# Attention with a cluster mask and two mixer layers: another order of steps between the preparation and the first pair of heads

## What was changed

The first transposes of the centroids and their parts come before the second pair's queries. The scores of tile 0 come before the last transposes of k, and its exponential and the transposes of its probabilities (`TILE`) among the last similarities. The scores of tiles 1 to 3 stand between the mask rows, and the last `BACK` comes behind them. The third group's `BACK`, `BEST`, `EQ` and `FIRST` come later, as does the last `FIRST`. The similarities use two banks of `front` and no longer four; the third bank of probability transposes and the bank of the product with V change places, and with them the mixers' `hid` banks. The transfers of the first pair's one-hot rows are issued before its last four rows and its second V. `high`, `low` and the transposes move into functions that the preparation calls too; `high` and `low` do what they did.

```diff
+EARLY_S = 4
 def pair_steps(first, last):
-        if t + 2 < TPP or not last:
+        if (t + 2 < TPP or not last) and not (first and t + 2 < EARLY_S):
             steps.append(("S", t + 2, 0))
...
-        steps += [("AV", G - 1, p) for p in before] + [("T", t, 0)] + [("AV", G - 1, p) for p in after]
+        own = [] if first and t == 0 else [("T", t, 0)]
+        steps += [("AV", G - 1, p) for p in before] + own + [("AV", G - 1, p) for p in after]
...
-        t_bank = [back[0][:, 0:BANK], back[0][:, BANK:2 * BANK], back[1][:, 0:BANK]]
-        av_bank = back[1][:, BANK:BANK + GW]
+        t_bank = [back[0][:, 0:BANK], back[0][:, BANK:2 * BANK], back[1][:, BANK:2 * BANK]]
+        av_bank = back[1][:, 0:GW]
...
-        pe_steps = T_order[0:2] + [("CENT", 0, 0)]
+        pe_steps = T_order[0:1] + [("CENT", 0, 0)] + T_order[1:2]
         for n in range(len(T_order) - 2):
             pe_steps += [T_order[n + 2], sim_order[n]]
-            if n > 0 and n % 4 == 0:
+            if n in (4, 8):
                 pe_steps += [("BACK", n // 4 - 1, 0)]
...
-        pe_steps += [sims[LAST][2], ("OH", 0, 0), sims[LAST][3], ("OH", 0, 1), ("S", 0, 0), ("S", 1, 0), ("BACK", LAST, 0)]
+        pe_steps.insert(pe_steps.index(T_order[-1]), ("S", 0, 0))
+        pe_steps += [("BACK", LAST - 1, 0), sims[LAST][2], sims[LAST][3], ("TILE", 0, 0), ("S", 1, 0), ("OH", 0, 0),
+                     ("S", 2, 0), ("OH", 0, 1), ("S", 3, 0), ("BACK", LAST, 0)]
...
-        def sim_place(i, u):
+        def sim_place(u):
 
-            at = BANK * (2 * (i % 2) + u)
+            at = BANK * (2 + u)
             return front[:, at:at + GW]
...
-        dve_steps = T_order[0:2] + [("CENT", 0, 0)] + T_order[2:7]
-        for i in range(LAST):
+        dve_steps = T_order[0:1] + [("CENT", 0, 0)] + T_order[1:7]
+        for i in range(LAST - 1):
             low = T_order[4 * i + 7:4 * i + 11]
             dve_steps += [("BEST", i, 0), ("EQ", i, 0)] + low[0:2] + [("FIRST", i, 0)] + low[2:4]
-        dve_steps += [("MAX", 0, 0), ("MAX", 1, 0), ("BEST", LAST, 0), ("EQ", LAST, 0)]
+        dve_steps += [("MAX", 0, 0), T_order[-1], ("BEST", LAST - 1, 0), ("EQ", LAST - 1, 0), ("TILE", 0, 0), ("MAX", 1, 0),
+                      ("MAX", 2, 0), ("FIRST", LAST - 1, 0), ("MAX", 3, 0), ("BEST", LAST, 0), ("EQ", LAST, 0)]
...
-            for row in range(2 * PAIRS, 24):
+            for row in range(2 * PAIRS, 20):
                 head_row(0, row // 12, row % 12)
             head_v(0, 0)
-            head_v(0, 1)
             for u in range(2):
                 sp.wait_ge(ohq_copied, u + 1)
...
+            for row in range(20, 24):
+                head_row(0, row // 12, row % 12)
+            head_v(0, 1)
...
# ScalarE
                 elif kind == "OH":
                     act.wait_ge(oh_tr, u + 1)
                     mask_rows(u, ohT[u], place[kind, i, u][:, 0:S]).then_inc(oh_copied, 1)
+                    exp(0, u + 1)
+                elif (kind, i) == ("BACK", LAST - 1):
+                    exp(0, 0)
+                elif kind == "TILE":
+                    for half in range(2):
+                        high(0, 0, half)
...
-            exp(0, 0)
...
-                    if t + 1 < TPP or not last_pair:
+                    if (t + 1 < TPP or not last_pair) and not (first_pair and t < 2):
                         exp(g, t + 1)
...
# VectorE
-                    if t + 2 < TPP or not last_pair:
+                    if (t + 2 < TPP or not last_pair) and not (first_pair and t + 2 < EARLY_S):
                         rowmax(g, t + 2)
...
-                    low(t, 0)
-                    low(t, 1)
-                    if first_pair and t == 0:
+                    for half in range(0 if first_pair and t == 0 else 2):
+                        low(g, t, half)
+                    if first_pair and t == 1:
                         first_link(LAST)
...
# TensorE, transposes of a tile
+            def transpose_tile(g, n):
+
+                if g is 0 and n == 0:
+                    place_free("TILE", 0, 0)
+                elif g is 0 and n == 1:
+                    pe.wait_ge(oh_copied, 2)
+                elif g is 0 and n == 2:
+                    pe.wait_ge(oh_eq, LAST + 1)
+                pe.wait_ge(exp_done, g * TPP + n + 1)
...
# TensorE, preparation
-                            wait(pe, oh_eq, i - 1)
+                        if i > 0:
+                            pe.wait_ge(sim_copied, 2 * (i - 1) + u + 1)
...
-                    if i == LAST:
-                        pe.wait_ge(oh_copied, 1)
+                    if i == 1:
+                        pe.wait_ge(oh_eq, 1)
+                    elif i == LAST - 1:
+                        place_free(kind, i, u)
+                    elif i == LAST:
+                        pe.wait_ge(oh_copied, 2)
...
# TensorE, first pair
-                        if first_pair and n == 0:
-                            pe.wait_ge(oh_copied, 2)
-                        if first_pair and n == 1:
-                            pe.wait_ge(oh_eq, LAST + 1)
...
+                        transpose_tile(g, n)
                         if first_pair and n in (2, 3):
                             onehot_piece(2 * n - 4)
...
# mixers
-        acc, hid = bank[0:NT], bank[NT:]
+        acc, hid = bank[0:NT], bank[:NT - 1:-1]
```

More of the change, by code:

```diff
@@ L111, in attention @@
         front = ctx.enter_context(nc.psum_tensor("front", [P, 4 * BANK], F32))
-        back = [ctx.enter_context(nc.psum_tensor(f"back{i}", [P, 2 * BANK], F32)) for i in range(2)]
+        backs = ctx.enter_context(nc.psum_tensor("back", [P, 4 * BANK], F32))
+        back = [backs[:, 2 * BANK * i:2 * BANK * (i + 1)] for i in range(2)]
         s_slot = [front[:, 2 * BANK * i:2 * BANK * i + S] for i in range(2)]
-        t_bank = [back[0][:, 0:BANK], back[0][:, BANK:2 * BANK], back[1][:, 0:BANK]]
-        av_bank = back[1][:, BANK:BANK + GW]
+        t_bank = [back[0][:, 0:BANK], back[0][:, BANK:2 * BANK], back[1][:, BANK:2 * BANK]]
+        av_bank = back[1][:, 0:GW]
         HT = NT // 2
@@ L232, in attention @@
         in_front = ("T", 0, 1)
-        back_steps = [step for step in pe_steps if step[0] in ("T", "OHQ", "OH") and step != in_front]
+        back_steps = [step for step in pe_steps if step != in_front and (
+            step[0] in ("T", "OHQ", "OH", "TILE") or step == ("BACK", LAST - 1, 0))]
         place = {step: back[n % 2] for n, step in enumerate(back_steps)}
-        place[in_front] = front[:, 2 * BANK:4 * BANK]
-        assert place["OH", 0, 0] is back[1]
-        def sim_place(i, u):
-            at = BANK * (2 * (i % 2) + u)
+        place[in_front] = front[:, 0:2 * BANK]
@@ L241, in sim_place @@
+        assert place["TILE", 0, 0] is back[0] and place["OH", 0, 0] is back[1]
+        def sim_place(u):
+            at = BANK * (2 + u)
             return front[:, at:at + GW]
         def sim_back(i):
-            return front[:, 2 * BANK * (i % 2):2 * BANK * (i % 2) + 2 * BANK] if i < LAST else back[1][:, :]
-        dve_steps = T_order[0:2] + [("CENT", 0, 0)] + T_order[2:7]
-        for i in range(LAST):
+            if i < LAST - 1:
+                whole = front[:, 0:2 * BANK].rearrange("p (n x) -> p n x", n=2)
+            elif i < LAST:
+                whole = place["BACK", i, 0].rearrange("p (n x) -> p n x", n=2)
+            else:
+                whole = backs[:, BANK:3 * BANK].rearrange("p (n x) -> p n x", n=2)
+            return whole[:, :, 0:SIMS]
@@ L263, in centroid_blocks @@
                 yield (c_blk[own, w, :, :].rearrange("p r (s y) -> p r s y", s=4)[:, :, :, at:at + C],
-                       front[own, 0:P].rearrange("p (r s c) -> p r s c", s=4, c=C))
+                       front[own, 2 * BANK:2 * BANK + P].rearrange("p (r s c) -> p r s c", s=4, c=C))
         def centroids_of(w, head):
@@ L488, in mask_rows, with high @@
                 return nc.scalar.activation(dst, lead, ACT.Sign)
+            def high(g, t, half):
+                G, n = t // GT, 2 * t + half
+                act.wait_ge(p_tr, g * (2 * TPP) + n + 1)
+                if t % GT == 0 and half == 0:
+                    wait(act, av_done, g * GPP + G - 1)
+                nc.scalar.activation(
+                    pT_hi[G % 2][:, HT * half:HT * half + HT, P * (t % GT):P * (t % GT) + P],
+                    t_bank[n % 3][:, 0:HT * P].rearrange("p (n c) -> p n c", c=P), ACT.Copy).then_inc(p_hi, 1)
             for kind, i, u in pe_steps:
@@ L504, in scalar @@
                     wait(act, sim_tr, i - 1)
-                    nc.scalar.activation(simT[i % 2][u], sim_place(i, u),
+                    nc.scalar.activation(simT[i % 2][u], sim_place(u),
                                          ACT.Copy).then_inc(sim_copied, 1)
@@ L547, in body @@
                         fin(t // GT - 2)
-                    high(t, 0)
-                    high(t, 1)
+                    for half in range(0 if first_pair and t == 0 else 2):
+                        high(g, t, half)
```

(57 more changed lines are left out.)

## The program it belongs to

```python
q_n = q / (norm(q) + 1e-06); k_n = ...; c_n = centroids / (norm(centroids) + 1e-06)   # centroids: 8 x 16 x 64
q_assign = argmax(einsum('bhsd,hcd->bhsc', q_n, c_n), axis=-1)
k_assign = argmax(einsum('bhsd,hcd->bhsc', k_n, c_n), axis=-1)
mask = q_assign[:, :, :, None] == k_assign[:, :, None, :]
scores = where(mask, q @ k.T / sqrt(D), -1000000000.0)
attn = softmax(scores)
x = attn @ v                                # then to (batch, 768, 512)
h = x.T @ U @ V;              u = x + h.T;  x = u + relu(u @ w_ch1) @ w_ch2
h = relu(x.T @ w_tok1) @ w_tok2; u = x + h.T;  out = u + relu(u @ v_ch1) @ v_ch2
```

## Baseline

| | |
|---|---|
| time, median of 3 runs | 762.26 us (762.22 to 762.45) |
| profiled execution | 762.38 us, its span 760.4 us |
| busy TensorE | 749.3 us (99%) |
| busy VectorE, ScalarE, GpSimd | 554.8, 386.8, 266.2 us |
| granted clock of TensorE | 1.00 in the whole span |
| chain that ended last, by engine | PE 92%, DVE 3%, ACT 1%, DMA 1% |

### One profiled run, no edit

The page is one execution under the profiler, slowest core; times in us unless marked ns, Lnnn a source line. Parts: engine busy times, 40 slices in busy tenths (PEclk is TensorE's granted clock), DMA queues, the critical chain, the costliest instruction groups (busy, mean ns, idle before and its releaser), DMA issues.

```text
span 760.4 us, 12500 instructions
## 1 busy us (share of the span) xinstructions
PE 749.3 (99%) x4187; PEld 676.4 (89%) x4187; DVE 554.8 (73%) x865; ACT 386.8 (51%) x702; POOL 266.2 (35%) x278
## 2 busy tenths in 40 slices
PE   8989999999999999999999999999999999999998
PEld 7979999999999898988898889988988989889986
DVE  4789999999999777666777555556955556975554
ACT  4687888888888655343353222344440354423410
POOL 1351332233577522311565212235461244423000
PEclk9999999999999999999999999999999999999999
DMA  9735354444534013422111022111211111341002
GB/s 310 179 106 147 97 126 104 115 118 102 128 91 123 1 57 114 144 83 76 55 56 56 29 68 71 56 56 56 83 29 56 55 57 56 100 150 56 28 29 83
DMA packets 64043, 66.65 MB, mean 88 GB/s; under 512 B 6400, under 2 KB 53824, under 8 KB 64000
## 3 DMA queue, kind: packets, MB, share of 16 engines
q1 hardware_dynamic: 63856, 66.05, 30.4%
q10 hardware_dynamic: 144, 0.03, 0.0%
HBM read 42.27 MB, written 4.72 MB: 62 GB/s over the span
## 4 chain that ended last, share of the span: by engine, by line
PE 92%; DVE 3%; SPq 1%; ACT 1%; DMA 1%; issue 1%; POOL 0%; ACTq 0%
PE bank L1257 30%; PE bank L1235 25%; PE back L781 7%; PE front L677 4%; PE back L799 4%; PE back L801 4%; PE front L680 4%; PE bank L1161 2%; PE bank L1176 2%; PE front L701 2%; PE bank L1207 2%; PE back L739 1%; PE bank L1187 1%; PE back L810 1%; SPq L285 1%; PE bank L1130 1%
## 5 line engine op out<-in xcount | busy, mean ns | idle before, releaser
L1397 ACT ACTIVATE qT_hi<-h 128x768 fp32r<-128x768 f32 x52 | 44.0, 846 | 221.9 <-DVE h L1594 168.7
L1257 PE MATMUL bank<-w_hi,kT_hi 128*128 128x512 f32 x336 | 133.2, 396 | 0.0
L1257 PE MATMUL bank<-w_lo,qT_hi 128*128 128x512 f32 x336 | 132.6, 395 | 0.0
L1257 PE MATMUL bank<-w_hi,qT_hi 128*128 128x512 f32 x336 | 131.5, 391 | 0.1
L1235 PE MATMUL bank<-bc_lo,a_hi 128*128 128x384 f32 x364 | 122.5, 337 | 0.0
L1235 PE MATMUL bank<-bc_hi,a_hi 128*128 128x384 f32 x364 | 122.4, 336 | 0.0
L1235 PE MATMUL bank<-bc_hi,a_lo 128*128 128x384 f32 x364 | 121.8, 335 | 0.0
L1594 DVE TENSOR_TENSOR h<-bank,h 128x384 f32<-128x384 f32 x130 | 69.6, 551 | 53.1 <-PE bank L1235 53.0
L1069 POOL TENSOR_TENSOR a_raw<-a_raw 128x256 f32<-128x256 f32 x26 | 24.6, 945 | 237.2 <-DMA a_raw<-in_moe_w_ch_dram 237.2
L1582 DVE SCALAR_TENSOR_TENSOR kT_hi<-h,qT_hi 128x768 fp32r<-128x768 f32 x52 | 65.4, 1259 | 54.2 <-ACT qT_hi L1397 54.1
L632 DVE TENSOR_TENSOR pT_lo<-back,pT_hi 128x384 fp32r<-128x384 f32 x192 | 97.9, 551 | 5.5 <-ACT pT_hi L531 2.6
(11 more groups left out here) (166 smaller groups left out, 1400.3 us busy)
## 6 DMA issues: line engine op xcount, KB each, us to landing
a_raw<-in_moe_w_ch_dram SPq DMA_DIRECT2D x56, 256.0 KB, 3.2
w_raw<-in_moe_w_ch_dram SPq DMA_DIRECT2D x56, 256.0 KB, 2.7
Q<-qT_hi SPq DMA_DIRECT2D x64, 96.0 KB, 2.2
K<-kT_hi SPq DMA_DIRECT2D x64, 96.0 KB, 2.2
q_raw<-in_q_dram SPq DMA_DIRECT2D x8, 384.0 KB, 5.4
k_raw<-in_k_dram SPq DMA_DIRECT2D x8, 384.0 KB, 6.7
Q<-qT_lo SPq DMA_DIRECT2D x32, 96.0 KB, 2.1
K<-kT_lo SPq DMA_DIRECT2D x32, 96.0 KB, 2.1
```

Of the source, the lines that this page charges most:

```text
L1257: last = nc.tensor.matmul(acc[k][:, :], y[hs_at(n)][:, e, k * P:(k + 1) * P], w[n % 2][:, e, :], start=(start and i == 0), stop=(stop and ...
L1397: nc.scalar.activation(hs_hi[0][:, e, :], h[:, e, :], ACT.Relu).then_inc(hs_hi_made, 1)
```

## On the chip

Change in run time: +0.61%.

The changed kernel takes 766.73 us (median of 7 executions, 764.98 to 773.14) against 762.26 us: it is 0.61% slower (ratio 1.0061, 95% interval 1.0039 to 1.0083). In a second session it took 766.91 us against 762.67 us (1.0047, 1.0031 to 1.0063). The forecast was 764.3 us with a range up to 765.9 us; the direction was right, and the loss of 4.5 us is more than twice the forecast one.

What follows compares the result with a forecast made beforehand. TensorE was taken to bound the kernel (busy 749.3 of 760.4 us). The start's -1.0 us and the one-hot piece's +3.1 us summed to +2.1 us, giving 764.3 us, range 761.0 to 765.9.

Steps and rivals of the forecast that it cites:

- The start: Start: with one query low moved behind the low centroid part, first similarities start about 1.0 us earlier, and this should last.
- The chain of the mask: Handover: longer VectorE chain before the last equality; first one-hot piece at about 53.3 us, 3.1 us later than 50.18.
- The sum: Whole kernel: -1.0 us at the start and +3.1 us at the handover give +2.1 us; TensorE has next to no idle time behind.
- The way to a faster kernel: Mask chain ends ahead of the piece, weaving closes about 1 us of gaps, plus the start: about 760.3 us; faster 0.14.

Runs made afterwards that it cites:

- a wait of 1.27 us: The kernel before, with GpSimd making the last group's one-hot rows twice so that they are ready 1.5 us later: 764.80 us against 762.60 (ratio 1.0032).

## Looking back

### Why the time came out higher than forecast

The change makes the kernel 4.5 us slower (762.26 to 766.73 us). The main cause is that the mask of the second batch is ready later. GpSimd makes its last one-hot rows (the rows that say which cluster a token is in), and TensorE transposes them in four pieces, of which the first stays behind the transposes of tile 2. Before that first piece TensorE now stands still for 3.62 us, and its clock falls to 1.2 GHz and stays there for over 6 us. With the last group's rows made early, from another group's comparison, the loss was gone (762.77 us beside 762.83 of the kernel before). A 3.0 us delay of the rows put into the kernel before brought at least that loss without any of the new order (769.34 beside 762.60), and 27 transposes of the identity in the wait of that kernel took over half of it off again (765.79).

**The start, forecast at -1.0 us: right.** The low part of the centroids was moved ahead of one of the two query lows on VectorE for which it had to wait. The first similarities start at 8.09 to 8.81 us in the nine profiles with the centroid parts moved and at 9.11 to 9.80 in the five without, 0.9 us earlier in the mean. Alone it makes the kernel 0.8 us faster (761.77 beside 762.60, ratio 0.9986, 0.9977 to 0.9995).

**The chain of the mask, forecast at +3.1 us: right.** The forecast followed the new order of VectorE: four row maxima, two tile lows and the third maximum of the mask ahead of the last equality, then GpSimd's split of V in front of the last product. That gave 53.3 us for the first piece, or 52.3 with the start's gain. Measured: 52.01 us, against 50.18 before. Counted from the first similarities, the piece came 2.9 us later.

**The sum, +2.1 us: here the step failed.** The forecast added up the start's gain and the piece's delay, ended there, and took all work behind the piece at its old length. That work ran at half clock: 7.15 us from the piece to the first product with V, 5.21 before, and 4.92 with the same wait filled by 36 transposes that nobody reads. So the term left out is about 2 us. The profile has 1.8 us of delay at the piece and 1.9 us more at the product with V (59.16 us, 55.39 before). With the wait filled the kernel came to 764.82 us beside 762.83 (ratio 1.0039, 1.0026 to 1.0052), near the forecast's +2.1 us. A piece 3.1 us later with the same work ahead of it is a standstill of some 3 us. The kernel before had no wait of that length (1.04 us at most within the handover, 1.74 us at the start), so its clock of 1.00 said nothing about one; the forecast gave that neither a term nor room in its range, which ended 0.8 us too low.

The Trainium skill, in "TensorE: Matmul & The Clock Gate", section "HAM oscillation — how this bites in real kernels", describes this: an idle gap throttles the array to half rate, and the work behind it starts cold. The trace agrees (0.50 right behind the standstill). The Trainium skill, in the same page's section "Terms", puts the penalty at the throttled time times one minus the granted share. By that rule the mean clock of 0.56 from 52.0 to 59.2 us gives, as an estimate, some 6.3 us throttled and a penalty of 3.2 us; the filled wait measured 2.2 us, and the measurement decides.

**Whether more is left is not settled.** The profile accounts for 3.8 us at the product with V, and its whole span is 3.4 us above that of before. The medians of the time differ by 4.5 us in one session and 4.2 in the other, the median spans of the second by 4.4 us. But the intervals of the two ratios come to 3.0 to 6.3 us and 2.4 to 4.8 us, and both hold the 3.8 us, so a further loss in the usual execution is not shown. Two things were seen in some executions only: waits of 0.6 to 1.3 us of the second pair's scores for their mask rows, whose transfers start once the last piece is stored, and, in the longest execution, a wait of 3.17 us for the first pair's, with half clock behind it from 36 to 42.7 us. With eight rows and a V moved behind those small transfers of the first pair the median was still 766.28 us, and tile 0's scores did not wait, so that wait is not the cause of the usual loss.

**The way to a faster kernel, 760.3 us,** needed the chain of the mask to end ahead of the piece. It did not. And with the wait for the last rows taken away the weaving brought nothing beyond the start: the first product with V began at 54.63 us, and at 54.3 us in the kernel before with only the centroid parts moved. That fits with VectorE, which is busy 97% from 45 to 50 us in the kernel before, but was not tested apart.

### What to carry to other kernels

When steps are woven together, follow the one chain that crosses several engines (here equality, product, maximum, subtraction) to the first instruction of the bottleneck engine that needs it: here its end moved by what was put in front of it on VectorE. A forecast standstill of TensorE has to be priced with the clock behind it, and not by its length alone: in the profiles here waits of 2.84 and 3.62 us cost another 1.6 to 2.2 us behind them, and a wait of 1.27 us nothing more. Even that short one is not safe to price at its length: the kernel with it lost 2.2 us in the median. Test each part of such a change alone: the small one at the start was worth 0.8 us, and the whole change lost more than five times that.

### What the runs showed of the hardware

A run of transposes of the identity into a bank that is free anyway kept the clock at 1.00: 36 of them in front of the first piece turned 7.15 us of work behind it into 4.92, and 27 of them, in the kernel before with its rows 3.0 us late, turned 6.82 us into 4.98. VectorE and ScalarE did not set the pace in the slow 7 us: they were busy for 3.21 and 4.99 of 7.20 us.

Whether a given wait costs the clock differs between executions. In one profile, waits of 1.24 us for the first keys and 0.45 us for the centroid part were followed by half clock from 9.6 to 13.0 us; in the kernel before, the wait of 1.74 us for the centroid part was followed by none.

The same small transfer, K's one-hot rows (48 KB), took 2.1 to 5.1 us in the median to land; in the changed kernel alone it took 5.1 us in the longest execution and 2.2 us in the other one profiled. In the longest the 16 DMA engines were still busy at 36 us (share 0.91), and in the other one at under half from 30 to 40 us (share 0.45).
